# Where an attention and experts kernel splits its expert weights, what TensorE does in the fill, and a 65th element for the squares' guard

### What does this kernel compute?

```python
# attention: 4 batches, 12 heads, 448 tokens, head size 64
q_n = q / sqrt(mean(q * q) + 1e-6) * g_q          # k_n alike
attn = softmax(q_n @ k_n.T / 8)
x = (attn @ v) as [1792, 768]
# dense layer, 768 -> 2048 -> 768
x = square(relu(x @ w_in)) @ w_out
# 8 experts, one for each token (argmax of x @ w_gate), 768 -> 1024 -> 768
for e in range(8):
    rows = e_idx == e
    out[rows] = gate_w[rows] * sigmoid(x @ w_output_gate)[rows, e] * (relu(x[rows] @ w1[e]) @ w2[e])
```

### What does the change do?

Three things. The first expert's weights are split under the last dense batch (ScalarE the high parts, VectorE the low ones), whose loads for w2 now go ahead of those for w1; for the other experts ScalarE and VectorE split w1 and the first five chunks of w2 (`HEAD`), and GpSimd splits the last three, high and low, once VectorE is done with the five. In a tile the hidden half is rectified ahead of the scaling, which ScalarE does for both halves, and the first turn of the hidden values comes after three up blocks of the second half rather than two. TensorE gets products of the identity in the attention's fill, and 96 transposes of it ahead of the experts. The squares get a 65th element per row, 64 times the guard 1e-6, so that the sum needs no scaling step; the factor of 64 goes into the gain.

```diff
-        sq = asb("sq", [QP, 2, TB, D])
+        sq = asb("sq", [QP, 2, TB, D + 1])
...
+        HEAD = 5
+        TAIL = C2 - HEAD
+        W2_AT, W1_AT = 3, C1 - 3
...  the loads, in the last dense batch
-                    if last and 1 <= c <= KD:
-                        load_w1(0, c - 1)
-                    elif last and KD < c <= KD + C2:
-                        load_w2(0, c - 1 - KD)
+                    if last and 1 <= c <= C2 // 2:
+                        load_w2(0, 2 * c - 2)
+                        load_w2(0, 2 * c - 1)
+                    elif last and C2 // 2 < c <= C2 // 2 + KD:
+                        load_w1(0, c - 1 - C2 // 2)
...  GpSimd
+            pool.memset(sq[:, :, :, D:D + 1], D * EPS_RMS).then_inc(eps_set, 1)
...
-                pool.wait_ge(mean_sq, i + 1)
-                pool.tensor_tensor(rrms[r][:].rearrange("p a t -> p (a t)"), msq[r][:].rearrange("p a t -> p (a t)"),
+                pool.wait_ge(sums_sq, i + 1)
+                pool.tensor_tensor(rrms[r][:].rearrange("p a t -> p (a t)"), ssq[r][:].rearrange("p a t -> p (a t)"),
...
-            with pool.Fori(0, E) as e:
+            _, end = tiles_of(pool, 0)
+            with pool.Fori(0, end) as n:
+                store_tile(n)
+            with pool.Fori(1, E) as e:
                 first, end = tiles_of(pool, e)
+                pool.wait_ge(w2_low_head, HEAD * e + HEAD)
                 pool.wait_ge(tile_done, first + 1)
-                for c in range(C2):
-                    if c < HALF_C:
-                        pool.wait_ge(w2_high_act, HALF_C * e + c + 1)
-                    else:
-                        pool.wait_ge(w2_high_dve, HALF_C * e + c - HALF_C + 1)
-                    pool.tensor_tensor(w2_lo[c][:], w2_raw[c][:], w2_hi[c][:].bitcast(F32), ALU.subtract).then_inc(w2_low, 1)
+                for c in range(HEAD, C2):
+                    pool.wait_ge(w2_loaded[c], 16 * e + 16)
+                pool.wait_ge(tail_free, e)
+                pool.tensor_tensor(gate[:], gate[:], gate[:], ALU.mult).then_inc(tail_free, 1)
+                for c in range(HEAD, C2):
+                    pool.tensor_copy(w2_hi[c][:], w2_raw[c][:]).then_inc(w2_high_tail, 1)
+                for c in range(HEAD, C2):
+                    pool.wait_ge(w2_high_tail, TAIL * e + c - HEAD + 1)
+                    pool.tensor_tensor(w2_lo[c][:], w2_raw[c][:], w2_hi[c][:].bitcast(F32), ALU.subtract).then_inc(w2_low_tail, 1)
...  ScalarE, in the last dense batch
+            def first_expert(b, c):
+                if W2_AT <= c < W2_AT + C2:
+                    high_w2(0, c - W2_AT)
+                if c >= W1_AT:
+                    act.wait_ge(w_in_low, C1 * b + c + 1)
+                    act.wait_ge(w_out_low, C1 * b + c + 1)
+                    for k in ((0, 1, 2), (3,), (4, 5))[c - W1_AT]:
+                        high_w1(0, 0, k)
+                        high_w1(0, 1, k)
...  ScalarE, in a tile
+                act.wait_ge(up_a_done, n + 2)
+                act.activation(h[:, 0:HALF_F], banks[:, UP_A, 0:HALF_F], ACT.Relu).then_inc(h_a_set, 1)
+                scale_sums(n)
...  VectorE
-                dve.tensor_reduce(ssq[r][:], sq[:], AX_X, ALU.add).then_inc(sums_sq, 1)
-                dve.wait_ge(sums_sq, i + 1)
...
-                dve.tensor_scalar(msq[r][:], ssq[r][:], 1.0 / D, EPS_RMS, ALU.mult, ALU.add).then_inc(mean_sq, 1)
+                dve.tensor_reduce(ssq[r][:], sq[:], AX_X, ALU.add).then_inc(sums_sq, 1)
...
+                    if not more and W2_AT < c <= W2_AT + HALF_C:
+                        low_w2(0, c - W2_AT - 1)
...
+                    dve.wait_ge(up_done, C1 * B)
+                    for half in range(2):
+                        for k in range(KD // 2):
+                            low_w1(0, half, k)
...
+            for half in range(2):
+                for k in range(KD // 2, KD):
+                    low_w1(0, half, k)
             read_logits(B - 1)
...
+            for c in range(HALF_C, C2):
+                low_w2(0, c)
             keep_meta(0)
...
+                for half, k in W1_PIECES:
+                    low_w1(e, half, k)
+                for c in range(HEAD):
+                    low_w2(e, c)
...  TensorE
+            def keep_warm(n):
+                for _ in range(n):
+                    pe.matmul(banks[:, 7, 0:P], ident[:], ident[:], start=True, stop=True)
...
+                    keep_warm(18)
+                if filling(u, m) and m > FIRST + 1:
+                    keep_warm(6)
...
+            with pe.Fori(0, 12) as _:
+                for _ in range(8):
+                    pe.transpose(banks[:, 7, 0:P], ident[:], ident[:])
             turn_rows(0)
```

More of the change, by code:

```diff
@@ L78, in attention_moe_kernel @@
         squared = sem("squared")
-        mean_sq = sem("mean_sq")
+        eps_set = sem("eps_set")
         sums_sq = sem("sums_sq")
@@ L139, in attention_moe_kernel @@
         w1_low = sem("w1_low")
-        w2_high_act = sem("w2_high_act")
-        w2_high_dve = sem("w2_high_dve")
-        w2_low = sem("w2_low")
+        w2_high_head = sem("w2_high_head")
+        w2_high_tail = sem("w2_high_tail")
+        w2_low_head = sem("w2_low_head")
+        w2_low_tail = sem("w2_low_tail")
         row_loaded = sem("row_loaded")
@@ L155, in attention_moe_kernel @@
         tile_done = sem("tile_done")
-        y_set_act = sem("y_set_act")
-        y_set_dve = sem("y_set_dve")
+        y_set = sem("y_set")
+        y_numbers_set = sem("y_numbers_set")
         y_stored = sem("y_stored")
@@ L160, in attention_moe_kernel @@
         passed = sem("passed")
+        tail_free = sem("tail_free")
         xt_turned = sem("xt_turned")
@@ L183, in attention_moe_kernel @@
         ssq = [asb(f"ssq{r}", [QP, 2, TB]) for r in range(2)]
-        msq = [asb(f"msq{r}", [QP, 2, TB]) for r in range(2)]
         rrms = [asb(f"rrms{r}", [QP, 2, TB]) for r in range(2)]
@@ L254, in attention_moe_kernel @@
         turnstile = lsb("turnstile", [QP, 1])
+        gate = lsb("gate", [QP, 1])
         row_table = lsb("row_table", [QP, TABLE], I32)
@@ L291, in attention_moe_kernel @@
         at[0] = x_tail
-        w2_lo = [lsb(f"w2_lo{c}", [P, DM], F32R) for c in range(6)]
+        w2_lo = {c: lsb(f"w2_lo{c}", [P, DM], F32R) for c in (0, 1, 4, 5, 6, 7)}
         assert at[0] <= layer_base - PAIRS * S * 4
         at[0] = xlo_tail
-        w2_lo += [lsb(f"w2_lo{c}", [P, DM], F32R) for c in range(6, C2)]
+        for c in (2, 3):
+            w2_lo[c] = lsb(f"w2_lo{c}", [P, DM], F32R)
+        assert at[0] <= layer_base - PAIRS * S * 4 + (B - 1) * KD * S * 4
         h = lsb("h", [P, F2])
@@ L314, in attention_moe_kernel @@
         RANK_BANK = 6
+        W1_PIECES = [(half, k) for half in range(2) for k in range(KD)]
+        HEAD = 5
+        TAIL = C2 - HEAD
+        W2_AT, W1_AT = 3, C1 - 3
         LOGITS_AT, PIECES_AT, RANKS_AT, STORE_AT = 0, 2, 2 + 2 * TB, 4 + 2 * TB
@@ L373, in tiles_of @@
         def tiles_of(eng, e):
-            first = eng.value_load(first_tile[0:1, ds(e, 1)], min_val=0, max_val=TILES - 1)
-            end = eng.value_load(end_tile[0:1, ds(e, 1)], min_val=1, max_val=TILES)
+            if isinstance(e, int) and e == 0:
+                return 0, eng.value_load(end_tile[0:1, 0:1], min_val=1, max_val=TILES)
+            first = eng.value_load(first_tile[0:1, ds(e, 1)], min_val=1, max_val=TILES - 1)
+            end = eng.value_load(end_tile[0:1, ds(e, 1)], min_val=2, max_val=TILES)
             return first, end
@@ L473, in _ @@
             sp.dma_start(xrow[:], sorted_rows[0:BT]).then_inc(row_loaded, 16)
+            sp.wait_ge(w1_low, 2 * KD)
             with sp.Fori(0, E - 1) as e:
@@ L477, in _ @@
                     load_w1(e + 1, k)
-                for c in range(C2):
-                    sp.wait_ge(w2_low, C2 * e + c + 1)
+                for c in range(HEAD):
+                    sp.wait_ge(w2_low_head, HEAD * e + c + 1)
+                    load_w2(e + 1, c)
+                for c in range(HEAD, C2):
+                    sp.wait_ge(w2_low_tail, TAIL * e + c - HEAD + 1)
                     load_w2(e + 1, c)
@@ L569, in _ @@
             pool.memset(turnstile[:], 0.0).then_inc(passed, 1)
+            pool.memset(gate[:], 0.0).then_inc(tail_free, 1)
             pool.iota(int_io[:], pattern=[[1, TABLE]], base=0, channel_multiplier=0).then_inc(io_set, 1)
@@ L601, in store_tile @@
             def store_tile(n):
-                pool.wait_ge(y_set_act, n + 1)
-                pool.wait_ge(y_set_dve, n + 1)
+                pool.wait_ge(y_set, 2 * n + 2)
+                pool.wait_ge(y_numbers_set, n + 1)
                 pool.wait_ge(passed, n + 1)
@@ L630, in square @@
                     act.wait_ge(sums_sq, i)
-                act.activation(sq[:], qk_raw[r][:], ACT.Square).then_inc(squared, 1)
+                act.activation(sq[:, :, :, 0:D], qk_raw[r][:], ACT.Square).then_inc(squared, 1)
             def exp_half(u, m, c):
@@ L775, in finish_pair, with high_w1, high_w2 @@
```

(173 more changed lines are left out.)

7 lines of the change are left out of this document (removed).

### What does the profiler show before the change?

How to read it: one execution, slowest core, us unless ns; L and a number is a source line. 1 busy time by engine, 2 the same in 40 slices (tenths; PEclk the granted TensorE clock), 3 DMA queues, 4 the chain that set the end, 5 groups by cost and what they waited for, 6 DMA issues and landing times.

```text
span 1192.8 us, 17668 instructions
## 1 busy us (share of the span) xinstructions
PE 1122.8 (94%) x5480; PEld 940.1 (79%) x5481; DVE 646.7 (54%) x1025; ACT 607.4 (51%) x991; POOL 511.1 (43%) x374
## 2 busy tenths in 40 slices
PE   4999999999999999999999999993999969999997
PEld 3666666666799999999999999993788857988786
DVE  6888888888355546454645542324441584242441
ACT  5888888887444435544444424322451534242451
POOL 6444555453445324453444422231642476014642
PEclk9999999999999999999999999997899989999999
DMA  2243222223233323325233434512653577125611
GB/s 71 62 125 85 57 58 58 58 58 106 91 107 122 112 80 107 106 82 177 79 106 106 152 133 171 189 56 74 225 188 115 186 275 248 52 92 199 237 40 53
DMA packets 118695, 140.14 MB, mean 117 GB/s; under 512 B 30739, under 2 KB 90643, under 8 KB 118656
## 3 DMA queue, kind: packets, MB, share of 16 engines
q1 hardware_dynamic: 113264, 120.81, 31.3%
q0 software_dynamic: 2800, 11.71, 2.6%
q10 hardware_dynamic: 2592, 7.12, 1.8%
HBM read 124.74 MB, written 16.17 MB: 118 GB/s over the span
## 4 chain that ended last, share of the span: by engine, by line
PE 78%; POOL 8%; DVE 5%; issue 3%; ACT 2%; ACTq 1%; DMA 1%; SPq 0%; POOLq 0%; DVEq 0%
PE banks L1217 12%; POOL w_lo L619 7%; PE banks L1313 7%; PE banks L1320 7%; PE banks L1317 7%; PE banks L1254 7%; PE banks L1256 7%; PE banks L1255 7%; PE banks L1378 5%; PE banks L1179 3%; PE banks L1202 3%; PE banks L1203 3%; ACT w_hi L831 2%; PE banks L1365 2%; PE banks L1367 2%
## 5 line engine op out<-in xcount | busy, mean ns | idle before, releaser
L551 POOL TENSOR_TENSOR wout_lo<-w_raw,wout_hi 128x768 fp32r<-128x768 f32 x64 | 119.2, 1863 | 269.1 <-ACT wout_hi L722 262.9
L619 POOL TENSOR_TENSOR w_lo<-w_raw,w_hi 128x768 fp32r<-128x768 f32 x64 | 135.8, 2155 | 118.0 <-ACT w_hi L835 115.7
L1217 PE MATMUL banks<-prob,v_ones 112*128 112x448 f32 x384 | 167.9, 541 | 0.7 <-ACT even_raw L669 0.7
L938 DVE TENSOR_TENSOR g_raw<-g_raw 128x448 f32<-128x448 f32 x64 | 53.7, 839 | 167.9 <-ACT g_raw L732 167.9
L1313 PE MATMUL banks<-g_hi,wout_lo 128*128 128x448 f32 x384 | 144.0, 375 | 0.0
L1254 PE MATMUL banks<-xhi,win_lo 128*128 128x448 f32 (+1 forms) x384 | 141.0, 367 | 1.1 <-DVE logits L981 1.1
L1317 PE MATMUL banks<-g_lo,wout_hi 128*128 128x448 f32 x384 | 141.9, 369 | 0.0
L1320 PE MATMUL banks<-g_hi,wout_hi 128*128 128x448 f32 x384 | 141.8, 369 | 0.0
L1255 PE MATMUL banks<-xlo,win_hi 128*128 128x448 f32 (+1 forms) x384 | 140.4, 366 | 0.0
L1256 PE MATMUL banks<-xhi,win_hi 128*128 128x448 f32 (+1 forms) x384 | 140.3, 365 | 0.0
L510 POOL TENSOR_TENSOR rrms<-msq,neg_half 112x8 f32<-112x8 f32 x48 | 78.6, 1638 | 127.4 <-DVE msq L872 127.2
(11 more groups left out here) (169 smaller groups left out, 2312.7 us busy)
## 6 DMA issues: line engine op xcount, KB each, us to landing
w_raw<-in_moe_w_in_dram SPq DMA_DIRECT2D x64, 384.0 KB, 4.0
w_raw<-in_moe_w_out_dram SPq DMA_DIRECT2D x64, 384.0 KB, 4.5
w_raw<-in_moe_w_dram SPq DMA_DIRECT2D x48, 512.0 KB, 5.9
w_raw<-in_moe_w_dram SPq DMA_DIRECT2D x64, 384.0 KB, 4.5
xrow<-sorted_rows ACTq DMA_DIRECT2D x18, 386.0 KB, 3.1
qk_raw<-in_q_dram SPq DMA_DIRECT2D x48, 112.0 KB, 2.3
qk_raw<-in_k_dram SPq DMA_DIRECT2D x48, 112.0 KB, 2.2
v_ones<-in_v_dram SPq DMA_DIRECT2D x48, 112.0 KB, 2.5
```

The lines of the kernel that those rows point to most:

```text
L551: pool.tensor_tensor(wout_lo[c % 2][:], w_raw[c % RAW][:, 1], wout_hi[c % 2][:].bitcast(F32), ALU.subtract).then_inc(w_out_low, 1)
L619: pool.tensor_tensor(w2_lo[c][:], w2_raw[c][:], w2_hi[c][:].bitcast(F32), ALU.subtract).then_inc(w2_low, 1)
L1217: mm = pe.matmul(weigh, v_ones[r][:, t], prob[m % 3][:, t], start=(t == 0), stop=(t == TB - 1))
```

### How fast was the old version?

| | before |
|---|---|
| time, median of 3 runs | 1196.82 us |
| the profiled execution: its time, its span | 1194.48 us, 1192.8 us |
| mean granted TensorE clock | 0.986 |
| TensorE (PE) busy | 1122.8 us, 94% of the span |
| VectorE (DVE) busy | 646.7 us, 54% |
| ScalarE (ACT) busy | 607.4 us, 51% |
| GpSimd (POOL) busy | 511.1 us, 43% |
| PE in the chain that ended last | 78% |
| GpSimd's line 619 (low parts of w2) in that chain | 7% |

### Faster or slower?

The kernel now needs 3.5% less time.

The changed kernel takes 1155.09 us (median of 4, 1153.57 to 1156.04) where the kernel before took 1196.67 beside it: a ratio of 0.9652 (95% interval 0.9636 to 0.9669), or 41.6 us less. The forecast was 1170.

The account below looks back on a forecast made before the run. TensorE was taken as the bound, about 99% full in attention and dense layer, waiting in the experts for split weights. 9 + 16 + 2 - 0.5, about 27 us, gave 1170 us, 8 times in 10 between 1156 and 1184.

Parts of the forecast that it names:

- 16 us of 23 for experts 1 to 7: Later seven experts: of TensorE's waits for GpSimd (10.2), the hidden half (9.2) and VectorE's low parts (7.5), 16 us saved.
- 2 for the clock: Later seven experts: 2 us gained from TensorE's clock, 0.93 of full where experts of one tile follow each other.
- fear of the loads: Experts: some waiting expected to remain, since 262 GB/s already take 0.74 of the DMA engines and a faster pass asks more.
- 18.2 us for an unhindered tile: Expert tile without waits: 9.3 us of up blocks and turns, 8 down blocks of 1.05, a turn of 0.4.
- The order in the tile: Expert tiles: rectifying ahead of scaling cuts TensorE's 9.2 us wait for the hidden half, counted within the 16 us.
- The first expert: First expert's tile: weights split under the last dense batch, start near 832, end near 850.5 instead of 859.47; 9 us gained.
- The attention at nothing: Attention: the fill's idle products priced at nothing; one small VectorE step less per head moves little, TensorE being about 99% full.
- The scaling of both halves on ScalarE, at 0.5 us: Last sum, at the kernel's end: ScalarE scaling both halves costs 0.5 us.
- The way to a slower kernel: Experts: GpSimd's late tail holds down blocks 4 us at seven experts, 96 transposes delay first rows 8 us; 1203 us.

### Why was the prediction wrong?

The direction and the place were right: TensorE was kept waiting in the experts, for GpSimd's low parts and for the hidden half. The size was not: 27 us were forecast, with 14 either way, and 41.6 came. The median, 1155.09 us, lies 1 us below the range of 1156 to 1184.

**The main cause of the outcome.** For experts 1 to 7 five of the eight low parts of w2 were moved off GpSimd to VectorE, and GpSimd's rest, three chunks high and low, was put behind VectorE's share. With that alone undone the kernel took 1177.81 us instead of 1155.09: 22.7 of the 41.6 us. TensorE's waits that name GpSimd are half of it, 11.6 us. At one expert VectorE's twelve low parts of w1 took 18.69 us with GpSimd subtracting beside it, and 7.31 at the next, where GpSimd began late; this brought one more wait of 4.2 us, for a tensor that GpSimd doesn't write. TensorE's clock was 0.66 and 0.90 in windows with such idle time. Whether the smaller share or its place behind VectorE did more was not told apart.

**The step that failed: 16 us of 23 for experts 1 to 7, and 2 for the clock.** The prediction took TensorE's waits for GpSimd, for the hidden half and for VectorE's low parts, 23 us in all for these experts (21.0 in the trace, as 1.4 of GpSimd's 10.2 belong to the first expert), kept 16 of them and added 2 for the clock. Between the two traces the sixteen tiles after the first gained 30.6 us, not 18: listed waits fell from 25.7 us to 2.2, and 7.1 us came beside them. The waits were cut by a third for fear of the loads; the cut was unfounded: in the changed kernel's two windows of 20 us from 940 the DMA engines moved 358 and 342 GB/s, busy for 0.94 and 0.90 of the time, and TensorE was busy for 19.15 and 18.90 us of 20. And the listed waits were taken for the whole, without the 4.7 us of one wait for the low part of the hidden values or what doesn't show as a wait: the first products of the down blocks took 359 ns in the mean before and 349 after, 256 of them. The prediction had worked out a better measure itself, 18.2 us for an unhindered tile, and used it only for the first: sixteen of these are 291 us, the kernel before took 326.9, and 36 us were there to be had. The changed kernel takes 296.2, or 18.5 a tile.

**The order in the tile: right in size, with a second change beside it.** Rectifying ahead of scaling, with a later turn of the hidden half, was expected to save most of 9.2 us; with the old order alone the kernel took 1164.87 us, 9.8 slower. The diff also moves ScalarE's load of later rows ahead of its last copy, which the forecast passed over: put back alone, 1159.43 us, 4.3 slower, since 1.2 us more pass before the next expert's split and TensorE waits 7.5 us at seven changes of expert. The two main waits partly hide each other: undone together, GpSimd's share and the order cost 26.1 us, not 32.5.

**The first expert: 9 us forecast, 5.9 in the trace, 2.9 by the early split alone** (1158.03 us with this expert's weights split late, as in the kernel before). Splitting its weights under the last dense batch was to let the first tile start near 832 us and run at full clock, 18.2 us, to 850.5. Its up products took 0.43 us each for the first 6 us, not 0.23, and it needed 21.1. That it still ended at 850.55 is luck: it started at 829.49, since the dense layer had ended 2.95 us earlier. The late split cost 3.7 to 6.5 us of this stage in the traces, the less the longer TensorE ran at half clock in the kernel with the early one.

**The attention at nothing: mis-sized.** The identity products of the fill and the squares' dropped scaling step were priced at nothing. Between the traces the attention ends 4.4 us earlier, 1.8 of it in the fill. With the attention as before the kernel took 1157.51 us, 2.4 slower in the median, with ranges that overlap (1154.83 to 1158.63, 1153.57 to 1156.04), so the time alone does not settle this term. In the traces the first tile of the experts took 1.2 us longer in the changed kernel and hid that much of the gain; the clock there varied between kernels with the same attention (0.88 to 1.00 from 822 to 850 us), so this is not shown to come from the attention. The gate logits started 2.95 us earlier and not 4.4, as the dense layer took 1.4 us longer in the changed kernel's trace; the split beside its last batch is not the reason, since five more kernels with the same split had at most 0.6 us of this.

**The scaling of both halves on ScalarE, at 0.5 us: about right.** The end after the last product grew from 6.6 to 6.9 us.

**The way to a slower kernel** was a GpSimd share that begins late and holds the down products, with 96 transposes that delay the first rows. It did not come: GpSimd's three copies and three subtractions took 2.36 and 5.46 us, not 12.6 together, and TensorE waited for none of them; the transposes were done 2.1 us before the first rows came.

GpSimd's share and the order in the tile (undone together), the load of later rows, the first expert and the attention make 26.1 + 4.3 + 2.9 + 2.4 = 35.7 of the 41.6 us; by the ratios to the kernel before, which ran beside each, they make 38.2. The other 3 to 6 us stay open: each term is known to about 2 us, and the transposes, the loads' order, the scaling moved from VectorE to ScalarE and ways in which the parts act on each other have no run of their own.

### What carries over to other kernels?

Work out the stage as if the bounding engine never waited, from the rows of one undisturbed tile, and subtract: TensorE's listed waits over the sixteen tiles were 25.7 of the 36 us here; the rest showed as no wait, and a stretch at half clock (0.93 of full from 950 to 1000 us) and longer first products of the down blocks were part of it. Look at what VectorE and GpSimd do on weights in SBUF at the same time; a smaller share for GpSimd, behind VectorE's and ready when it is read, did more than any other part, 22.7 us. In an engine that runs in order, look at what stands between the end of one tile and the next expert's first copy, since 1.2 us of it made TensorE wait seven times.

### What did the runs show of the hardware?

- VectorE and GpSimd held each other up when both worked from SBUF, now the one and now the other: VectorE's twelve subtractions took 18.69 us against 7.31; its four copies 5.18 us in one place and 1.96 in another, where GpSimd's subtraction beside them took 4.57. GpSimd's subtractions took 2.19 us in the mean against 1.84 where they run behind VectorE's. A subtraction on VectorE with one input in PSUM kept its 0.68 us beside GpSimd.
- GpSimd copied 128x768 from f32 to fp32r in 0.82 us, less than half its subtraction of the same size.
- 96 transposes of the identity up to the first rows did not settle the clock of the first expert: with the same transposes the window from 822 to 850 us had 0.88 in three of seven kernels, the changed one among them, 0.94 in three, and 1.00 with GpSimd's parts put back.
- In the attention's fill the page of the profile gives the full clock for both kernels, but the longest weight load of the score products (line 1202 of the kernel before) was 304 ns before, in the fill, against a median of 174, and 178 ns in the changed kernel; with the attention put back it was 303. So without the products of the identity the fill began at half clock, and here, where no clock record stands, the durations tell more than the page.
